# Value products in thirds, the reciprocals' sum as a reduction, and SP's list reordered, in bucketed attention with two MLP layers

## The chip, the cores and the metric

The kernel runs on 1 core of one Trainium2 chip. The metric is the device time of a run in microseconds. A core has five engines with a queue each: TensorE (PE), VectorE (DVE), ScalarE (ACT), GpSimd (POOL) and SyncE (SP), which here only issues DMAs. Engines meet at semaphores, and each works through its own queue in order.

## The reference

Attention in 16 heads (2 x 8, 768 tokens of 64) in which a query sees only keys of its own bucket, and then two MLP layers on 1536 tokens:

```python
q_bits = (q @ proj > 0); k_bits = (k @ proj > 0)        # 6 bits a token
mask = q_bucket[:, None] == k_bucket[None, :]
scores = where(mask, q @ k.T / 8, -1e9)
attn = exp(scores - max); attn = attn / (sum(attn) + 1e-9)
x = attn @ v                                            # heads side by side: [1536, 512]
g1 = where(h > 0, h, exp(min(h, 0)) - 1), h = x @ w_in  # 512 -> 2048 -> 512
g2 = s * relu(h)**2 + b                                 # the second layer, same sizes
```

## The kernel before, in words

fp32 products are made from two parts: a rounded part (`hi`) and a rest (`lo`). Who computes the parts matters here: GpSimd splits q and k (`split_qk`, `L386`), v (`split_v`, `L419` and `L421`), the attention output x (`split_x`, `L404` to `L409`), weights (`split_w`, `L428` and `L430`) and a third of the transposed probabilities (`split_third`, `L394` and `L396`); ScalarE and VectorE split the other two thirds (`pt_hi`, `pt_lo`).

Attention runs over 8 **pairs** of heads, each of 12 **units** k = 0 to 11; a unit is 128 queries of one head against all 768 keys, t = k % 6 is its number in its head. Three units are a **group** g (0 to 3 in a pair), and k % 3 is the `third`. In a unit TensorE computes the scores of the unit after next (`L527`, `L528`), transposes the probabilities of its own (`L541`), and multiplies the group before with v into one PSUM bank `pv_ps` (`times_v`, `L555`, `L556`: 12 matmuls a group, six in each unit with third 1 and 2). VectorE takes the row minimum of the scores (`L797`), ScalarE the exponential with its row sum (`L686`).

The head after the present one is prepared beside this. ScalarE scales and rounds q and k, GpSimd splits them, TensorE multiplies with the hash planes (`signs`, two halves of three matmuls into `prep_ps`, at t = 0), VectorE makes `bits` (`L783`), and at t = 1 and 2 come `counts` and from them the penalty rows (`L792`).

A group's output is **normalised** on VectorE (`L830`): `pv_ps` times the reciprocal row sums, laid out along the free axis. For that layout the reciprocals (`invert`, `L811` and `L813`) go by DMA to DRAM (`put_inv`, `L282`) and come back as a broadcast to all partitions (`get_inv`, `L290`). Normalisation of group g stands at the end of the first unit of group g+2; `pv_ps` is free for the next products only after it. Two normalised groups meet by `move_first` (`L297`) and `move_second` (`L304`, `L305`), DMAs between partitions, and `split_x` adds them and splits the sum.

Nearly all DMAs are in one list, SP's (`pair` in the `sync` block). SP waits for each DMA's semaphores before it issues it, and everything behind stands still meanwhile. A `get_inv` waits for its `put_inv` to land; the third DMA of `copy_q` (`L257`) waits for GpSimd's split of q and k; `load_v` waits for the split of the v before. POOL's list of a pair is: third of group 0, x of the pair before (first half), q and k of the next even head, third 1, x (second half), third 2, v, a weight tile, q and k of the next odd head, third 3, v.

The MLP layers follow, in chunks of 512 tokens.

Of the kernel before, what the change touches and what calls it, by code (L numbers as in the profile page):

```python
# [13 lines left out]
P = 128  # L14
# [27 lines left out]
SIGN, CODE_A, CODE_B = 0, 1, 2  # L42
# [7 lines left out]
C_ID, C_CODE, C_THR, C_ZERO, C_END = 0, P, 2 * P, 2 * P + 1, 2 * P + 1 + HT  # L50
# [34 lines left out]
def build(nc, qk, v, planes_in, consts, w1_in, w1_out, w2_in, w2_out, s2, b2, out, inv_d):  # L85
    ctx = ExitStack()
    with ctx:
# [21 lines left out]
        zeros = cst[:, C_ZERO:C_ZERO + HT]  # L109
# [20 lines left out]
        row_sum = sb("row_sum", [P, UNITS], F32, att)  # L130
# [40 lines left out]
        zeros_ready = sem("zeros_ready")  # L171
        scale_ready = sem("scale_ready")
# [66 lines left out]
        def _(sp):  # L239
# [67 lines left out]
            def pair(i, prev=True, nxt=True, after=True):  # L307
                if prev:
                    put_inv(i, -1)
                    move_second(i - 1, 0)  # L310
                copy_k(2 * i + 1, 1)
                if prev:
                    get_inv(i, -1)
                put_inv(i, 0)
                if prev:
                    move_second(i - 1, 1)
                get_inv(i, 0)
                if nxt:
                    copy_q(2 * i + 2, 0)
                    if after:  # L320
                        load_qk(2 * i + 4, 0)
                put_inv(i, 1)
                move_first(i, 0)
                if nxt:
                    copy_k(2 * i + 2, 0)
                get_inv(i, 1)
                if nxt:
                    load_v(2 * i + 2)
                put_inv(i, 2)
                move_first(i, 1)  # L330
                get_inv(i, 2)
                if nxt:
                    copy_q(2 * i + 3, 1)
                    if after:
                        load_qk(2 * i + 5, 1)
                    load_v(2 * i + 3)
                    load_w(0, i + 1, 0, i + 1)
# [9 lines left out]
            load_v(1)  # L347
            load_qk(3, 1)
            load_w(0, 0, 0, 0)
# [5 lines left out]
            put_inv(PAIRS, -1)  # L355
            move_second(PAIRS - 1, 0)
            get_inv(PAIRS, -1)
# [24 lines left out]
        def _(pool):  # L382
# [5 lines left out]
            def split_third(i, g):  # L388

                G, buf = GROUPS * i + g, g % 2  # L390
                pool.wait_ge(pt_kept, 2 * G + 2)
                pool.nop(nofuse=True)
                src = pt_raw[:].rearrange("p (t c) -> p t c", t=TILES)
                nc.gpsimd.tensor_copy(pt_hi[buf][:, :, 0:P], src).then_inc(third_hi, 1)  # L394
                pool.wait_ge(third_hi, G + 1)
                nc.gpsimd.tensor_tensor(pt_lo[buf][:, :, 0:P], src, pt_hi[buf][:, :, 0:P].bitcast(F32),  # L396
                                        ALU.subtract).then_inc(third_split, 1)
# [86 lines left out]
        def _(pe):  # L484
# [113 lines left out]
            def unit(i, k, more=True):  # L598
# [18 lines left out]
                transpose_probs(i, u, k, 1)  # L617
                if third != 0 and not (first and k < HT):
                    times_v(i, k // HT - 1, range(3) if third == 1 else range(3, TILES))
                if follows and t == SIGN:  # L620
                    buckets_out(2 * head)
                    for n in range(2):
                        signs(head, par, n)
# [22 lines left out]
            for k in range(UNITS):  # L646
                unit(PAIRS - 1, k, more=False)
            hidden(0, 0, 0)
# [23 lines left out]
        def _(act):  # L672
# [9 lines left out]
            def exp(u, k):  # L682

                act.wait_ge(min_done, u + 1)
                wait(act, pt_done, 2 * u - 2)
                nc.scalar.activation(probs[k % 2][:].rearrange("p (n c) -> p n c", n=2), s_ps[k % 2][:, :, 0:HALF],  # L686
                                     ACT.Exp, bias=row_min[:, k:k + 1], scale=-1.0,
                                     accum_out=row_sum[:, k:k + 1]).then_inc(exp_done, 1)
# [41 lines left out]
            nc.scalar.activation(row_sum[:, 0:1], qk_scale[:], ACT.Exp)  # L730
# [47 lines left out]
        def _(dve):  # L778
# [28 lines left out]
            def invert(i, g):  # L807

                G, c = GROUPS * i + g, slice(g * HT, (g + 1) * HT)
                dve.wait_ge(exp_done, HT * G + HT)  # L810
                nc.vector.scalar_tensor_tensor(row_inv[:, c], row_sum[:, c], EPS, zeros, ALU.add, ALU.add).then_inc(sum_done, 1)  # L811
                dve.wait_ge(sum_done, G + 1)
                nc.vector.reciprocal(row_inv[:, c], row_inv[:, c]).then_inc(inv_done, 1)  # L813
# [18 lines left out]
            def unit(i, k, more=True):  # L832
# [4 lines left out]

                if k < UNITS - AHEAD or more:
                    row_minimum(u + AHEAD, (k + AHEAD) % UNITS)
# [4 lines left out]
                if third != 0:  # L844
                    split_lo(i, u, k, 1)
                elif not (first and k < 2 * HT):
                    normalise(i, k // HT - 2)
                if third == 2:
                    invert(i, k // HT)
                if follows and t == SIGN:  # L850
                    write_bits(head)

            nc.vector.memset(pt_hi[0][:, 0, :].bitcast(F32), 0.0).then_inc(zeros_ready, 1)
            dve.wait_ge(planes_landed, 16)
# [15 lines left out]
            for n in range(2):  # L870
                penalty(0, 0, n, pt_ps[n])
            for k in range(AHEAD):
# [73 lines left out]
```

## Time and profile before

| | |
|---|---|
| median of 3 runs (lowest to highest) | 799.93 us (794.26 to 800.75) |
| the profiled execution's own time | 795.12 us |
| its span | 793.3 us |
| TensorE busy | 764.0 us (96%) |
| VectorE busy | 425.5 us (54%) |
| ScalarE busy | 346.2 us (44%) |
| GpSimd busy | 288.4 us (36%) |
| TensorE busy in 400 to 793 us (MLP) | 389.98 of 393.00 us |
| granted TensorE clock | 0.999 |

The shares are means over two stages: attention ends at about 265 us, the MLP layers take the rest. In attention four engines are busy at once; in the MLP layers TensorE alone. A row of the trace gives the start of an instruction and its duration; where an engine stood idle before it, the idle time and what ended it stand in brackets. Matmuls overlap, so their pitch is read from one start to the next.

### The profile page before, as it was taken

How to read it: one execution, taken by the hardware profiler on the slowest of the kernel's cores; microseconds unless marked ns; L12 is line 12 of the kernel's file. 1: busy time of each engine (PE TensorE's matmuls, PEld its weight loads, DVE VectorE, ACT ScalarE, POOL GpSimd, SP SyncE). 2: the span in 40 equal slices, each digit the busy share in tenths (PEclk: the TensorE clock that was granted, in tenths of full speed). 3: DMA queues.
4: the chain of work that ended last, by engine and by line, in shares of the span. 5: the costliest groups of instructions: out<-in, count | busy, mean ns of one | idle time of the engine just before them, and what ended most of it. 6: DMA issues, size and time to landing. Idle time of an engine off the chain costs nothing.

```text
span 793.3 us, 12137 instructions
## 1 busy us (share of the span) xinstructions
PE 764.0 (96%) x3800; PEld 646.8 (82%) x3800; DVE 425.5 (54%) x687; ACT 346.2 (44%) x657; POOL 288.4 (36%) x230
## 2 busy tenths in 40 slices
PE   8989999899899999999999999999999999999998
PEld 6778888788788788888888888888888888888886
DVE  5879889899898567244233433343332432342333
ACT  7978898888887412223222322232121222122221
POOL 3669779678696577000000166670000000000000
PEclk9999999999999999999999999999999999999999
DMA  5567675766655244000000032320000100010001
GB/s 164 108 141 162 151 150 114 175 159 126 133 111 113 51 133 133 0 1 1 1 0 1 0 104 81 106 80 1 1 1 0 53 0 0 0 53 0 0 0 53
DMA packets 46312, 52.77 MB, mean 67 GB/s; under 512 B 8912, under 2 KB 34768, under 8 KB 46288
## 3 DMA queue, kind: packets, MB, share of 16 engines
q1 hardware_dynamic: 46064, 52.13, 26.9%
q10 hardware_dynamic: 224, 0.33, 0.2%
q8 instruction: 14, 0.23, 0.1%
q14 instruction: 10, 0.08, 0.0%
HBM read 32.73 MB, written 3.19 MB: 45 GB/s over the span
## 4 chain that ended last, share of the span: by engine, by line
PE 70%; POOL 13%; issue 8%; DMA 4%; SPq 2%; DVE 1%; POOLq 1%; ACT 0%; ACTq 0%
PE h_ps L575 33%; PE acc L593 33%; DMA w_raw<-x_second 3%; POOL kt L386 2%; POOL pt_hi L394 2%; POOL wa_lo L430 2%; POOL x_other L404 2%; POOL pt_lo L396 1%; POOL v_nat L421 1%; POOL wa_hi L428 1%; PE pt_ps L541 1%; POOL v_nat L419 1%; POOL xt_hi L407 1%; PE pv_ps L555 1%; PE pv_ps L556 1%
## 5 line engine op out<-in xcount | busy, mean ns | idle before, releaser
L763 ACT ACTIVATE r_sb<-h_ps 128x512 f32<-128x512 f32 x96 | 57.4, 598 | 368.0 <-PE h_ps L575 368.0
L901 DVE TENSOR_SCALAR g_sb<-e_sb,sb_scale 128x512 f32<-128x512 f32 x48 | 27.8, 578 | 158.4 <-ACT e_sb L766 158.4
L899 DVE SCALAR_TENSOR_TENSOR g_sb<-e_sb,h_ps 128x512 f32<-128x512 f32 x48 | 33.0, 688 | 135.5 <-ACT e_sb L766 135.1
L797 DVE TENSOR_REDUCE row_min<-s_ps 128x1 f32<-128x768 f32 x96 | 91.5, 954 | 9.9 <-PE s_ps L528 7.1
L686 ACT ACTIVATE probs<-s_ps,row_min 128x768 f32<-128x768 f32 x96 | 86.9, 905 | 13.4 <-DVE row_min L797 12.5
L541 PE MATMUL pt_ps<-cst,probs 128*128 128x128 f32 x576 | 86.0, 276 | 1.8 <-DVE pt_lo L804 1.3
L555 PE MATMUL pv_ps<-pt_hi,v_nat 128*128 128x384 f32 x192 | 69.7, 363 | 18.3 <-DVE x_second L830 11.1
L541 PEld LDWEIGHTS pt_ps<-cst,probs 128*128 128x128 f32 x576 | 67.5, 140 | 12.7 <-issue 6.6
L575 PE MATMUL h_ps<-xt_hi,wa_hi 128*128 (+1 forms) x192 | 74.8, 389 | 0.9 <-issue 0.9
L907 DVE TENSOR_TENSOR g_lo<-g_sb,g_hi 128x512 fp32r<-128x512 f32 x96 | 73.0, 760 | 3.3
L575 PE MATMUL h_ps<-xt_hi,wa_lo 128*128 (+1 forms) x192 | 74.7, 389 | 0.0
L575 PE MATMUL h_ps<-xt_lo,wa_hi 128*128 (+1 forms) x192 | 74.7, 389 | 0.0
L575 PE MATMUL h_ps<-xt_hi,wb_hi 128*128 (+1 forms) x192 | 74.7, 389 | 0.0
L575 PE MATMUL h_ps<-xt_lo,wb_hi 128*128 (+1 forms) x192 | 74.7, 389 | 0.0
L575 PE MATMUL h_ps<-xt_hi,wb_lo 128*128 (+1 forms) x192 | 74.7, 389 | 0.0
L428 POOL CAST wa_hi<-w_raw 128x1024 f32 (+1 forms) x16 | 17.6, 1100 | 151.7 <-PE acc L593 151.7
L804 DVE TENSOR_TENSOR pt_lo<-pt_ps,pt_hi 128x384 fp32r<-128x384 f32 x128 | 67.8, 552 | 4.9 <-ACT pt_hi L674 3.3
L527 PE MATMUL s_ps<-kt,qt 128*128 128x384 f32 x192 | 66.6, 347 | 2.8 <-DMA kt<-kt 1.4
L766 ACT ACTIVATE e_sb<-r_sb 128x512 f32<-128x512 f32 x96 | 60.7, 632 | 10.6
L556 PE MATMUL pv_ps<-pt_lo,v_nat 128*128 128x384 f32 x192 | 64.7, 337 | 0.0
L528 PE MATMUL s_ps<-kt,qt 128*128 128x384 f32 x192 | 64.6, 336 | 0.0
L674 ACT ACTIVATE pt_hi<-pt_ps 128x384 fp32r<-128x384 f32 x128 | 59.5, 494 | 9.4 <-PE pt_ps L541 8.0
(92 smaller groups left out, 1621.5 us busy)
## 6 DMA issues: line engine op xcount, KB each, us to landing
qt<-kt SPq DMA_DIRECT2D x45, 192.0 KB, 4.5
w_raw<-w_in_dram SPq DMA_DIRECT2D x32, 256.0 KB, 2.8
w_raw<-w_out_dram SPq DMA_DIRECT2D x32, 256.0 KB, 2.9
all_inv<-inv_dram SPq DMA_DIRECT2D x32, 192.0 KB, 3.8
raw<-qk_dram SPq DMA_DIRECT2D x15, 384.0 KB, 5.0
raw_v<-v_dram SPq DMA_DIRECT2D x16, 192.0 KB, 3.2
out_dram<-o_sb SPq DMA_DIRECT2D x12, 256.0 KB, 2.1
kt<-kt SPq DMA_DIRECT2D x15, 192.0 KB, 3.0
```

Source lines behind the costliest of these rows:

```text
L527: mm(s_ps[buf][:, n, 0:HALF], q1, kt1[par][:, cols], start=True, stop=False)
L528: last = mm(s_ps[buf][:, n, 0:HALF], q2, kt2[par][:, cols], start=False, stop=True)
L541: last = nc.tensor.transpose(pt_ps[n][:, r * P:(r + 1) * P], probs[k % 2][:, (n * HT + r) * P:(n * HT + r + 1) * P], ident)
L555: mm(pv_ps[:, 0:HALF], v_nat[par][:, kt, :], pt_hi[buf][:, kt, :], start=kt == 0, stop=False)
L556: last = mm(pv_ps[:, 0:HALF], v_nat[par][:, kt, :], pt_lo[buf][:, kt, :], start=False, stop=kt == TILES - 1)
L575: last = mm(bank[:], w[a][:, kt * P:(kt + 1) * P], x[b], start=n == 0, stop=n == 3 * KT - 1)
L593: last = mm(acc[n][:], lhs, rhs, start=f == 0 and j == 0, stop=f == FT - 1 and j == 2)
L686: nc.scalar.activation(probs[k % 2][:].rearrange("p (n c) -> p n c", n=2), s_ps[k % 2][:, :, 0:HALF], ACT.Exp, bias=row_min[:, k:k + 1], s ...
L766: nc.scalar.activation(e[:], r[:], ACT.Square if layer else ACT.Exp, scale=1.0 if layer else -1.0).then_inc(e_done, 1)
L797: nc.vector.tensor_reduce(row_min[:, k:k + 1], s_ps[k % 2][:, :, 0:HALF], AX.XY, ALU.min).then_inc(min_done, 1)
L804: tt(pt_lo[(k // HT) % 2][where], pt_ps[n][:, 0:HALF].rearrange("p (t c) -> p t c", t=HT), pt_hi[(k // HT) % 2][where].bitcast(F32), ALU.s ...
L907: tt(lo[:], g[:], hi[:].bitcast(F32), ALU.subtract).then_inc(g_ready, 1)
```

## The change

Five edits.

1. The value products of a group are made in thirds, four matmuls in each of three units, the last third in the first unit of the group after next (`times_v` with `range(2)`, `range(2, 4)`, `range(4, TILES)`). Normalisation moves from the end of that unit to the start of the unit behind it.
2. The signs' two halves stand in two units: the first at t = 5 of the head before (`SIGN_A`), the second at t = 0 (`SIGN_B`).
3. The sum of row sum and epsilon is a `tensor_reduce` over a pair of columns, the second of which holds epsilon, written once. It was a `scalar_tensor_tensor` with a tile of zeros.
4. Sum and reciprocal stand at the start of the unit with third 2, not at its end.
5. SP's list of a pair has another order, and the loads of v and weights are of the present pair. GpSimd's third waits in addition for the products of the group two before.

```diff
-SIGN, CODE_A, CODE_B = 0, 1, 2
+SIGN_A, SIGN_B, CODE_A, CODE_B = TILES - 1, 0, 1, 2
...
             def pair(i, prev=True, nxt=True, after=True):
                 if prev:
-                    put_inv(i, -1)
-                    move_second(i - 1, 0)
+                    get_inv(i, -1)
                 copy_k(2 * i + 1, 1)
                 if prev:
-                    get_inv(i, -1)
+                    move_second(i - 1, 0)
+                load_v(2 * i + 1)
+                load_w(0, i, 0, i)
                 put_inv(i, 0)
-                if prev:
-                    move_second(i - 1, 1)
                 get_inv(i, 0)
                 if nxt:
                     copy_q(2 * i + 2, 0)
-                    if after:
-                        load_qk(2 * i + 4, 0)
+                if prev:
+                    move_second(i - 1, 1)
+                if after:
+                    load_qk(2 * i + 4, 0)
                 put_inv(i, 1)
-                move_first(i, 0)
+                get_inv(i, 1)
                 if nxt:
                     copy_k(2 * i + 2, 0)
-                get_inv(i, 1)
+                move_first(i, 0)
+                put_inv(i, 2)
                 if nxt:
                     load_v(2 * i + 2)
-                put_inv(i, 2)
-                move_first(i, 1)
                 get_inv(i, 2)
                 if nxt:
                     copy_q(2 * i + 3, 1)
-                    if after:
-                        load_qk(2 * i + 5, 1)
-                    load_v(2 * i + 3)
-                    load_w(0, i + 1, 0, i + 1)
+                move_first(i, 1)
+                if after:
+                    load_qk(2 * i + 5, 1)
+                put_inv(i, 3)
...
             def split_third(i, g):
 
                 G, buf = GROUPS * i + g, g % 2
+                wait(pool, pv_done, G - 1)
+                pool.nop(nofuse=True)
                 pool.wait_ge(pt_kept, 2 * G + 2)
...
                 transpose_probs(i, u, k, 1)
+                if third == 0 and not (first and k < 2 * HT):
+                    times_v(i, k // HT - 2, range(4, TILES))
                 if third != 0 and not (first and k < HT):
-                    times_v(i, k // HT - 1, range(3) if third == 1 else range(3, TILES))
-                if follows and t == SIGN:
-                    buckets_out(2 * head)
-                    for n in range(2):
-                        signs(head, par, n)
+                    times_v(i, k // HT - 1, range(2) if third == 1 else range(2, 4))
+                if follows and t == SIGN_B:
+                    if first and k == 0:
+                        signs(head, par, 0)
+                    signs(head, par, 1)
+                if more and t == SIGN_A:
+                    buckets_out(2 * head + 2)
+                    signs(head + 1, 1 - par, 0)
...
-                nc.vector.scalar_tensor_tensor(row_inv[:, c], row_sum[:, c], EPS, zeros, ALU.add, ALU.add).then_inc(sum_done, 1)
+                nc.vector.tensor_reduce(row_inv[:, c], row_sum[:, c, :], AX.X, ALU.add).then_inc(sum_done, 1)
...
+                if third == 1 and not (first and k < 2 * HT):
+                    normalise(i, k // HT - 2)
+                if third == 2:
+                    invert(i, k // HT)
                 if k < UNITS - AHEAD or more:
                     row_minimum(u + AHEAD, (k + AHEAD) % UNITS)
...
                 if third != 0:
                     split_lo(i, u, k, 1)
-                elif not (first and k < 2 * HT):
-                    normalise(i, k // HT - 2)
-                if third == 2:
-                    invert(i, k // HT)
-                if follows and t == SIGN:
+                if follows and t == SIGN_B:
                     write_bits(head)
```

SP's queue, the first part of a pair in the loop, before (`L282` is the put of the reciprocals, `L290` the broadcast, `L304` and `L305` the second move, `L264` the k copy, `L254` to `L257` the q copies):

```order
L282 DMA inv_dram<-row_inv 128x3
...
L304 DMA x_other<-x_second 64x384
L305 DMA w_raw<-x_second 64x384
...
L264 DMA kt_1<-kt_1 64x768
...
L290 DMA all_inv<-inv_dram 128x384
...
L282 DMA inv_dram<-row_inv 128x3
...
L304 DMA x_other<-x_second 64x384
L305 DMA w_raw<-x_second 64x384
...
L290 DMA all_inv<-inv_dram 128x384
L254 DMA qt_0<-kt_0 64x768
L255 DMA qt_0<-kt_0 64x768
L257 DMA qt_0<-kt_0 64x768
```

The same part now, with the new line numbers (`L284` put, `L292` broadcast, `L306` and `L307` second move, `L266` k copy, `L256` to `L259` q copies, `L270` load of v, `L275` and `L276` of weights):

```order
L292 DMA all_inv<-inv_dram 128x384
...
L266 DMA kt_1<-kt_1 64x768
...
L307 DMA w_raw<-x_second 64x384
...
L270 DMA raw_v<-v_dram 128x384
...
L276 DMA w_raw<-w_out_dram 128x512
...
L284 DMA inv_dram<-row_inv 128x3
...
L292 DMA all_inv<-inv_dram 128x384
L256 DMA qt_0<-kt_0 64x768
L257 DMA qt_0<-kt_0 64x768
L259 DMA qt_0<-kt_0 64x768
...
L307 DMA w_raw<-x_second 64x384
```

The first put now stands at the end of the pair before; the loads of v and weights stood there and are now behind the first second-move; the other second-move was ahead of the broadcast of group 0 and is now behind that broadcast and the q copies.

VectorE's queue, the units t=0 and t=1 at the head of the loop, before:

```order
L797 TENSOR_REDUCE row_min<-s_ps 128x1
...
L830 TENSOR_TENSOR x_second<-pv_ps,all_inv 128x384
...
L783 TENSOR_SCALAR bits<-prep_ps 44x384
...
L797 TENSOR_REDUCE row_min<-s_ps 128x1
...
L804 TENSOR_TENSOR pt_lo<-pt_ps,pt_hi 128x3x128
```

and now (`L804` is the row minimum, `L837` normalisation, `L811` the rest of the transposed probabilities):

```order
L804 TENSOR_REDUCE row_min<-s_ps 128x1
...
L790 TENSOR_SCALAR bits<-prep_ps 44x384
...
L837 TENSOR_TENSOR x_second<-pv_ps,all_inv 128x384
...
L804 TENSOR_REDUCE row_min<-s_ps 128x1
...
L811 TENSOR_TENSOR pt_lo<-pt_ps,pt_hi 128x3x128
```

Normalisation went from ahead of `bits` (and of its wait for the signs) to behind it, in the unit t=1.

## Rows read from the trace of the kernel before

**Rows 1.** Windows: start:end and length; busy us of PE, PEld, DVE, ACT, POOL; clock, DMA share, GB/s.
```profile
150.00:190.00 40.00, 35.08 (x225) 31.70 (x224) 35.54 (x57) 32.38 (x69) 32.39 (x29) 1.00 0.62 141
```

**Rows 2.** Waits of TensorE over the span: us in total, times, longest.
```profile
PE pv_ps L555 <- DVE x_second L830: 11.1, 7, 1.9
PE pv_ps L555 <- DVE w_raw L830: 7.1, 6, 1.7
```

**Rows 3.** Timeline of TensorE: start, us, engine, line, operation [idle before].
```profile
158.12 0.34 PE L527 MATMUL s_ps<-kt,qt 128*128 128x384 f32 x1
...
163.78 0.34 PE L527 MATMUL s_ps<-kt,qt 128*128 128x384 f32 x1
...
165.06 0.44 PE L527 MATMUL s_ps<-kt,qt 128*128 128x384 f32 x1
...
168.03 0.41 PE L555 MATMUL pv_ps<-pt_hi,v_nat 128*128 128x384 f32 x1 [1.34 <-DVE w_raw L830]
...
169.15 0.34 PE L527 MATMUL s_ps<-kt,qt 128*128 128x384 f32 x1
...
173.93 0.34 PE L527 MATMUL s_ps<-kt,qt 128*128 128x384 f32 x1
```

**Rows 4.** Timeline of VectorE (bits) and of TensorE (first MLP matmul).
```profile
45.49 0.55 DVE L783 TENSOR_SCALAR bits<-prep_ps 44x384 bf16<-44x384 f32 x1
...
158.32 0.55 DVE L783 TENSOR_SCALAR bits<-prep_ps 44x384 bf16<-44x384 f32 x1
...
239.22 0.54 DVE L783 TENSOR_SCALAR bits<-prep_ps 44x384 bf16<-44x384 f32 x1
...
265.35 0.47 PE L575 MATMUL h_ps<-xt_hi,wa_hi 128*128 128x512 f32 x1 [0.88 <-issue]
```

**Rows 5.** Timeline of VectorE; last, line L811's durations (ns, min/median/max).
```profile
164.44 1.79 DVE L811 SCALAR_TENSOR_TENSOR row_inv<-row_sum,cst 128x3 f32<-128x3 f32 x1
...
167.23 0.65 DVE L830 TENSOR_TENSOR w_raw<-pv_ps,all_inv 128x384 f32<-128x384 f32 x1
...
175.18 0.94 DVE L797 TENSOR_REDUCE row_min<-s_ps 128x1 f32<-128x768 f32 x1
...
179.99 0.56 DVE L804 TENSOR_TENSOR pt_lo<-pt_ps,pt_hi 128x384 fp32r<-128x384 f32 x1
...
183.47 0.68 DVE L830 TENSOR_TENSOR x_second<-pv_ps,all_inv 128x384 f32<-128x384 f32 x1 [0.99 <-DMA all_inv<-inv_dram]
...
L811 DVE SCALAR_TENSOR_TENSOR row_inv<-row_sum,cst x32: 152/644/2165, 21.8 to 264.5; 128x3 f32<-128x3 f32 x32
```

**Rows 6.** Timeline of GpSimd.
```profile
163.81 2.39 POOL L430 TENSOR_TENSOR wa_lo<-w_raw,wa_hi 128x1024 f32 x1 [0.17 <-POOL wa_hi L428]
166.76 1.82 POOL L386 TENSOR_TENSOR kt<-raw,kt 128x768 fp32r<-128x768 f32 x1 [0.56 <-ACT kt L674]
...
180.35 1.01 POOL L404 TENSOR_TENSOR x_other<-w_raw,x_other 128x384 f32<-128x384 f32 x1 [3.77 <-DMA w_raw<-x_second]
...
183.44 1.84 POOL L386 TENSOR_TENSOR kt<-raw,kt 128x768 fp32r<-128x768 f32 x1
...
187.93 1.03 POOL L404 TENSOR_TENSOR x_other<-w_raw,x_other 128x384 f32<-128x384 f32 x1
...
198.85 1.81 POOL L386 TENSOR_TENSOR kt<-raw,kt 128x768 fp32r<-128x768 f32 x1 [0.21 <-ACT kt L674]
```

**Rows 7.** Timeline of SP: start and length of the issue, not of the transfer.
```profile
62.02 0.51 SPq L282 DMA_DIRECT2D inv_dram<-row_inv  x1
...
66.30 0.32 SPq L290 DMA_DIRECT2D all_inv<-inv_dram  x1
...
176.27 0.60 SPq L305 DMA_DIRECT2D w_raw<-x_second  x1
```

**Rows 8.** Line L282 (the put), 60 to 255 us.
```profile
DMA to landing us min/median/max: 1.8/3.3/5.3
```

**Rows 9.** Line L305 (the second move), 60 to 255 us.
```profile
DMA to landing us min/median/max: 2.1/2.5/4.7
```

More of the change, by code:

```diff
@@ L47 @@
 SIGN_ROWS = BIT_ROWS + 2 * BITS
-C_ID, C_CODE, C_THR, C_ZERO, C_END = 0, P, 2 * P, 2 * P + 1, 2 * P + 1 + HT
+C_ID, C_CODE, C_THR, C_END = 0, P, 2 * P, 2 * P + 1
 def constants():
@@ L108, in build @@
         onehot_bias = cst[BUCKETS:P, C_THR:C_THR + 1]
-        zeros = cst[:, C_ZERO:C_ZERO + HT]
         top, low = slice(0, DH), slice(DH, P)
@@ L129, in build @@
         pt_lo = [sb(f"pt_lo{n}", [P, TILES, HALF], F32R, att) for n in range(2)]
-        row_sum = sb("row_sum", [P, UNITS], F32, att)
+        row_sum = sb("row_sum", [P, UNITS, 2], F32, att)
         row_min = sb("row_min", [P, UNITS], F32, att)
@@ L171, in build @@
         zeros_ready = sem("zeros_ready")
+        eps_ready = sem("eps_ready")
         scale_ready = sem("scale_ready")
@@ L346, in _ @@
             copy_q(1, 1)
-            load_v(1)
             load_qk(3, 1)
-            load_w(0, 0, 0, 0)
             pair(0, prev=False)
@@ L354, in _ @@
             pair(PAIRS - 1, nxt=False, after=False)
-            put_inv(PAIRS, -1)
+            get_inv(PAIRS, -1)
             move_second(PAIRS - 1, 0)
-            get_inv(PAIRS, -1)
             move_second(PAIRS - 1, 1)
@@ L647, in _ @@
                 unit(PAIRS - 1, k, more=False)
+            times_v(PAIRS, -2, range(4, TILES))
             hidden(0, 0, 0)
@@ L687, in exp @@
                                      ACT.Exp, bias=row_min[:, k:k + 1], scale=-1.0,
-                                     accum_out=row_sum[:, k:k + 1]).then_inc(exp_done, 1)
+                                     accum_out=row_sum[:, k, 0:1]).then_inc(exp_done, 1)
             def split_hi(i, u, k, n):
@@ L729, in _ @@
             act.wait_ge(scale_ready, 1)
-            nc.scalar.activation(row_sum[:, 0:1], qk_scale[:], ACT.Exp)
+            nc.scalar.activation(row_sum[:, 0, 0:1], qk_scale[:], ACT.Exp)
             act.wait_ge(k0_in, 16)
@@ L845, in unit @@
                     split_lo(i, u, k, 1)
-                elif not (first and k < 2 * HT):
-                    normalise(i, k // HT - 2)
-                if third == 2:
-                    invert(i, k // HT)
-                if follows and t == SIGN:
+                if follows and t == SIGN_B:
                     write_bits(head)
             nc.vector.memset(pt_hi[0][:, 0, :].bitcast(F32), 0.0).then_inc(zeros_ready, 1)
+            nc.vector.memset(row_sum[:, :, 1:2], EPS).then_inc(eps_ready, 1)
             dve.wait_ge(planes_landed, 16)
@@ L871, in _ @@
                 penalty(0, 0, n, pt_ps[n])
+            dve.wait_ge(eps_ready, 1)
             for k in range(AHEAD):
```

## The prediction, made before the changed kernel was run

> **What bounds the kernel now.** I read the windows first. In the MLP stages TensorE is busy without a gap (the table above), so nothing is to be won there. In 150 to 190 us, inside the attention loop, it is busy 35.08 of 40.00 us, at a granted clock of 1.00, and VectorE 35.54, so that two engines are near their limit [rows 1]. The list of TensorE's waits says for whom: the value products wait for the normalisation (`L830`), 11.1 us in 7 waits and 7.1 us in 6 [rows 2]. So at most some 20 us are at stake, all in attention.
>
> Then one pair of heads, in order of time. TensorE starts unit t=1 at 158.12, t=3 at 163.78, t=4 at 165.06, t=5 at 169.15 and the next t=1 at 173.93 [rows 3]. That is 2.83 us for each of t=1 and t=2, 1.28 for t=3, 4.09 for t=4 and 2.39 for each of t=5 and t=0. In t=4 the products start at 168.03 after 1.34 us of waiting; without the wait that unit would last as t=5 does, so it holds 1.70 us of stall. Six units without stall are 2 x 2.83 + 1.28 + 3 x 2.39 = 14.1 us, a pair 28.2 us. The pair as it is: `bits` at k=0 stands at 45.49 in pair 1 and at 239.22 in pair 7 [rows 4], six pairs of 32.3 us.
>
> Why is the normalisation late? VectorE's rows show two reasons [rows 5]. In the half around 166 us the three-column sum starts at 164.44 and lasts 1.79 us, to 166.23; GpSimd's `L430` runs from 163.81 to 166.20 [rows 6]. The same instruction took 152 ns at its shortest [rows 5]. So it waits for GpSimd's instruction to end, and normalisation stands behind it. In the other half VectorE waits 0.99 us before 183.47 for the broadcast of the reciprocals [rows 5]: there the SP queue is late.
>
> GpSimd comes third. From one split of q and k for an odd head to the next its rows go: end at 168.58 (166.76 + 1.82), sum of x at 180.35, second sum at 187.93, next split ends at 200.66 [rows 6]. That is 32.1 us a round, the pair's own length. Of these it waits for the move of `x_second` before 180.35: `L305` issued at 176.27, landed some four microseconds later [rows 6, 7].
>
> **The change, part by part.** I cost three bounds on a pair and take the longest.
>
> (1) TensorE. The matmuls are the same ones, moved: t=1 and t=2 lose two of six products, t=3 (and t=0) gain them, half of the signs goes from t=0 to t=5. A product matmul is issued every 0.17 us (2.39 us for the four scores, six transposes and six products of t=5). Their sum stays 14.1 a half, 28.2 a pair. Normalisation starts when the products of a group end, and the next group's stand behind a unit's scores and transposes, 1.28 us (the t=3 of now) against its 0.65 [rows 3, 5]. The stall of t=4 goes: 4.1 us a pair. If this were the only bound: 6 x (32.3 - 28.2) = 25 us.
>
> (2) VectorE. The sum as a reduction has one SBUF operand. Normalisation also has one (the other is in PSUM), and at 167.23 it took its usual 0.65 us inside GpSimd's 166.76 to 168.58 [rows 5, 6]. So I take 0.15 us, the shortest of the old form; the ends are 0.15 and its median of 0.64 [rows 5]. Writing epsilon once, and the wait for it, lie in the start-up beside the first loads and cost nothing; there is no cover to lose later. But order matters. After the change t=1 does `bits`, then normalisation, then the row minimum, and t=1 and t=2 together give TensorE only 2 x (2.83 - 0.35) = 4.96 us. VectorE needs, from the minimum of t=1 to the end of the last `pt_lo` of t=2, 180.55 - 175.18 = 5.37 us [rows 5]. Adding: `bits` starts 0.2 us into t=1 (158.32 against 158.12 [rows 3, 4]) and takes 0.5, normalisation 0.6, then 5.37 and 0.28 for sum and reciprocal: 6.9 us after t=1 began. The second transposes of t=3 want that result at 4.96 + 1.0 = 6.0. So a new wait of about 1 us a half: 15.2 a half, 30.5 a pair.
>
> (3) The ring through GpSimd and the SP queue. SP waits in order, so a moved DMA also moves what is behind it. I count from the end of the odd head's split, X = 0. SP issues three DMAs (`L257`, first move of x, load of q and k), some 0.6 us each, and reaches the put of the reciprocals at 2.0. The next entry, its own broadcast, waits for the put to land. Puts landed in 1.8 to 5.3 us, median 3.3 [rows 8]; the one of 62.02, right behind such a load, let its broadcast go at 66.30, 4.3 us later [rows 7]. I take 4.0, between the two, nearer to the like case: 6.0. Then broadcast, k copy and the two moves, half a microsecond each: `L305` issued at 7.5. The moves land in 2.1 to 4.7, median 2.5 [rows 9]; with a broadcast and a copy ahead I take 2.9, so GpSimd starts x at 10.5. It was 11.8 (180.35 - 168.58): this place gains 1.3. Then 4.93 us of GpSimd work as now (180.35 to 185.28, 183.44 + 1.84 [rows 6]) to the even head's split, 15.4. Meanwhile SP has issued the v and w loads (9.8), the put of group 0 (10.1, landing 3.4: 13.5) and its broadcast, and stands in the three q copies, whose third needs that split: 15.5. Only behind it comes the second move, issued at 16.7, landed at about 3.0: 19.7. Now the second sum of x starts 187.93 - 185.28 = 2.7 us after that split, without waiting for a DMA; then it would start 4.3 after. That loses 1.7. From there to the next X is 12.5 (187.93 to 200.66, less 0.2 waited [rows 6]). Round: 19.8 + 12.5 = 32.3 us. Before, the same sum is 32.1.
>
> So the ring, and not TensorE, is the longest: **32.3 us a pair, as now**, and the signs, which now stand a unit earlier, wait for GpSimd's split in place of the products waiting for normalisation. Pair 0 has no moves of x and stays. Pair 1 enters the ring with the first place alone: -1. Five rounds of +0.2 give 1. Pair 7 has no split left to wait for: from its `bits` to the first MLP matmul, now 26.1 us [rows 4], it needs 2 x 2.48 + 3.0 (t=3 with the lag) + 8 x 2.04 (2.39 less two products) + 0.7 for the last products, 25.0: -1. **Sum: -1 us.** The MLP stages follow unchanged; their weight loads hang on the last x as now.
>
> The profiled execution is 795.12 us (span 793.3); the median of the three runs is 799.93. The sum gives 794 against the first and 799 against the second; the runs span 794 to 801, so I forecast the middle, **797**. A rival's change counts from 798.
>
> One rule to weigh here. The put took 3.3 us at the median and 4.3 behind a load [rows 7, 8]. The Trainium skill, "DMA: Bandwidth & Descriptors", section "Anatomy of one DMA — SWDGE (gpsimd) path", gives a fixed part of about 2.0 us plus bytes over 436 GB/s, measured on the other issuing path; by it, an estimate, the put would land in 2.0 and a move in 2.2 us, the ring would fall under bound (2), and the forecast would be that of rival A. The trace is against the put's part: only its minimum of 1.8 us agrees.
>
> **Rivals.** A measurement of this kernel tells about 1% (8 us) from no change.
>
> A, *the ring does not bind.* With the shortest rows (put 1.8, move 2.1) `L305` is issued at 5.3 and lands at 7.4, within the 8.0 us that GpSimd fills with other work there (168.58 to 176.58, where its 3.77 us of waiting begin [rows 6]); at the second place 3.4 against 2.7. The round of 32.1 less 3.8 and 0.2 of waiting plus 0.7 is 28.8, under 30.5, so VectorE binds: 6 x (30.5 - 32.3) = -11, with pair 7 -12: 786. For it: the loads that stood ahead of the moves are now behind them. Against: the medians, and DMA engines that are busy for 0.62 of this window [rows 1]. Chance 0.28, with the cases where the ring falls in between.
>
> B, *neither binds*: VectorE's lag is absorbed, because its waits shift. -25: 773. The rows of t=1 and t=2 show VectorE gapless, against it. 0.07.
>
> C, *slower*: the ring binds harder. The place is the second move, which the change puts behind the broadcast that waits for the put of group 0, and behind three q copies. With a put of 4.7 us behind the loads of v and w (between 4.3 [rows 7] and the 5.3 at most [rows 8]) and a move of 4.7 [rows 9], SP is at the copies at 15.3, `L305` goes out at 17.7 and lands at 22.4; the round is 34.9 us, and 5 x 2.8 - 2 gives +12: 810. For it: three more DMAs and a landing stand ahead of this move than now. Against: the v and w loads no longer meet it. It is slower by over 1% from a round of 34.1 us on. Chance 0.19; rounds of 32.5 to 34.1 stay in the forecast's band.
>
> D, *the reduction still waits for GpSimd* (0.64 us): 0.5 more a half in VectorE's chain, bound (2) becomes 31.5, still under 32.3. It alters only A, to 792. Chance 0.05, inside the others.
>
> **Numbers.** Forecast (change within +-1%) 0.46; faster by over 1% 0.35 (A, B); slower by over 1% 0.19 (C). Range 784 to 809: from just under A to just under C's price; B lies below it, and half of C above.
>
> **What the new profile would show.** Step 1: no wait of `pv_ps` products for normalisation. Step 2: the reduction at 0.15 us, and waits of `pt_ps` transposes for `pt_lo` of about 1 us, twelve or more. Step 3: `prep_ps` sign matmuls waiting for GpSimd's split of q and k, 1 to 2 us in each pair; GpSimd waiting for the moves at both sums of x; `bits` of k=0 still 32 us apart. If instead the signs never wait and the marks stand 30.5 us apart, step 3 was wrong.

## The result, and the profile after

| | before | after |
|---|---|---|
| median (lowest to highest), 4 runs each | 798.07 us (794.26 to 800.75) | 809.41 us (807.40 to 812.16) |
| profiled execution, its span | 795.12, 793.3 | 810.82, 809.0 |
| ratio after / before, 95% interval | | 1.0148 [1.0089, 1.0207] |

The kernel became 1.5% slower, 0.4 us above the top of the range. Rival C happened: the ring through GpSimd and SP binds harder. All of it is in the attention loop. `bits` at k = 0, timeline of VectorE after (start, us):

```profile
47.15 0.55 DVE L790 TENSOR_SCALAR bits<-prep_ps 44x384 bf16<-44x384 f32 x1 [0.91 <-PE prep_ps L502]
...
186.45 0.55 DVE L790 TENSOR_SCALAR bits<-prep_ps 44x384 bf16<-44x384 f32 x1 [0.92 <-PE prep_ps L502]
```

The mark of pair 7 stands at 255.41 and the first MLP matmul at 281.15. Against [rows 4]: the first mark is 1.7 us later, six pairs take 208.3 us and not 193.7 (34.7 a pair for 32.3), pair 7 takes 25.7 for 26.1, and the MLP stages 527.9 in both. Together 15.7 us, the difference of the two spans.

Work per 40 us, after, columns as in [rows 1]: VectorE lost 5.8 us of busy time there, at the same granted clock.

```profile
150.00:190.00 40.00, 34.74 (x216) 29.80 (x214) 29.74 (x53) 31.26 (x65) 30.04 (x27) 1.00 0.58 129
```

TensorE's waits after (total, times, longest). The waits for normalisation of [rows 2] are gone; the signs wait for GpSimd's split, the transposes for VectorE:

```profile
PE prep_ps L498 <- POOL kt L385: 14.0, 12, 1.7
PE pt_ps L542 <- DVE pt_lo L811: 12.0, 29, 0.6
PE s_ps L528 <- DMA kt<-kt: 4.0, 5, 1.4
```

SP's own waits from 50 to 260 us, after. SP hardly waits for the reciprocals any more (once, 0.3 us); it waits for puts to land, for the split (ahead of the third q copy) and for v:

```profile
SPq L290 <- DMA inv_dram<-row_inv: 64.1, 18, 5.3
SPq L259 <- POOL kt L385: 22.6, 10, 3.3
SPq L270 <- POOL v_nat L422: 21.4, 6, 4.6
SPq L284 <- DVE row_inv L820: 0.3, 1, 0.3
```

The same view of before (`L302`: second move, `L268`: load of v):

```profile
SPq L282 <- DVE row_inv L813: 27.5, 18, 3.4
SPq L288 <- DMA inv_dram<-row_inv: 23.2, 14, 4.2
SPq L302 <- DVE x_second L830: 19.6, 7, 3.6
SPq L268 <- POOL v_nat L421: 17.7, 12, 3.0
```

So before, SP mostly stood waiting for events of other engines that were still to come; after, it is mostly the landing of its own puts that holds it, and it is the one that is late: GpSimd's waits for the second moves grew from 37.3 to 57.9 us over the span. One round after, GpSimd's timeline (as [rows 6]): X, the end of the odd head's split, is 181.13 + 1.81 = 182.94.

```profile
181.13 1.81 POOL L385 TENSOR_TENSOR kt<-raw,kt 128x768 fp32r<-128x768 f32 x1
...
194.68 1.01 POOL L405 TENSOR_TENSOR x_other<-w_raw,x_other 128x384 f32<-128x384 f32 x1 [4.82 <-DMA w_raw<-x_second]
...
197.79 1.82 POOL L385 TENSOR_TENSOR kt<-raw,kt 128x768 fp32r<-128x768 f32 x1
...
205.22 1.01 POOL L405 TENSOR_TENSOR x_other<-w_raw,x_other 128x384 f32<-128x384 f32 x1 [2.93 <-DMA w_raw<-x_second]
...
215.85 1.80 POOL L385 TENSOR_TENSOR kt<-raw,kt 128x768 fp32r<-128x768 f32 x1
```

SP's timeline of the same round (as [rows 7]): third q copy, put, its broadcast, second move; then put of group 0, broadcast, third q copy, second move.

```profile
182.97 0.46 SPq L259 DMA_DIRECT2D qt<-kt  x1
...
184.89 0.33 SPq L284 DMA_DIRECT2D inv_dram<-row_inv  x1
188.28 0.32 SPq L292 DMA_DIRECT2D all_inv<-inv_dram  x1
...
190.12 0.60 SPq L307 DMA_DIRECT2D w_raw<-x_second  x1
...
192.72 0.33 SPq L284 DMA_DIRECT2D inv_dram<-row_inv  x1
197.44 0.33 SPq L292 DMA_DIRECT2D all_inv<-inv_dram  x1
...
199.64 0.46 SPq L259 DMA_DIRECT2D qt<-kt  x1
...
200.91 0.59 SPq L307 DMA_DIRECT2D w_raw<-x_second  x1
```

| from X, us | predicted | measured |
|---|---|---|
| put issued | 2.0 | 1.95 |
| `L307` issued (first place) | 7.5 | 7.2 |
| sum of x starts | 10.5 | 11.7 |
| even head's split ends | 15.4 | 16.7 |
| `L307` issued (second place) | 16.7 | 18.0 |
| second sum starts | 19.7 | 22.3 |
| next X | 32.3 | 34.7 |

The steps between hold within 0.3 us, but for the two landings of the moves: 4.6 us from issue to sum for 3.0, and 4.3 for 3.0. The landing of single moves, of before (first the one of 176.27, then of 184.75) and of after (190.12, 200.91):

```profile
DMA to landing us min/median/max: 3.9/3.9/3.9
DMA to landing us min/median/max: 2.1/2.1/2.1
```
```profile
DMA to landing us min/median/max: 4.4/4.4/4.4
DMA to landing us min/median/max: 4.2/4.2/4.2
```

The median of [rows 9] mixed two places that differ. In 140 to 220 us the first landed in 3.9 to 4.7 us, the second in 2.1 to 2.2. Over the whole loop the first place varied more: 2.2 us at 112.90, 4.7 at 207.80.

The chain of waits, 150 to 225 us, after, shares by line:

```profile
by line: DMA w_raw<-x_second 22.8%; issue 21.9%; DMA inv_dram<-row_inv 20.1%; POOL kt L385 7.3%; POOL x_other L405 4.0%; SPq L306 3.3%; POOL wa_hi L429 2.8%; SPq L259 2.6%; POOL pt_hi L395 2.2%; POOL xt_hi L408 2.1%; SPq L266 1.9%; SPq L292
```

The landings of puts and moves hold 43% of the chain. Of VectorE and TensorE nothing is among its costliest lines.

### The profile page after: what moved, and what is told of

It reads as the page before. It is cut to its first block, busy times and chain, and to the rows that moved or that the text cites. A ratio compares the mean times of both kernels' runs of the same rounds, so it can differ in the third digit from the quotient of the medians.

```text
span 809.0 us, 12158 instructions
## 1 busy us (share of the span) xinstructions
PE 769.8 (95%) x3800; PEld 643.8 (80%) x3800; DVE 406.1 (50%) x688; ACT 344.8 (43%) x657; POOL 287.7 (36%) x230
## 4 chain that ended last, share of the span: by engine, by line
PE 67%; DMA 11%; POOL 8%; issue 7%; SPq 4%; DVE 1%; POOLq 1%; ACT 0%; ACTq 0%; DVEq 0%
PE h_ps L576 32%; PE acc L594 32%; DMA w_raw<-x_second 6%; DMA inv_dram<-row_inv 4%; POOL kt L385 3%; POOL x_other L405 2%; SPq L306 1%; POOL wa_hi L429 1%; POOL pt_hi L395 1%; SPq L259 1%; POOL xt_hi L408 1%; POOL pt_lo L397 1%; DMA planes_raw<-planes_dram 0%; SPq L299 0%; PE pt_ps L542 0%
## 5 line engine op out<-in xcount | busy, mean ns | idle before, releaser
L804 DVE TENSOR_REDUCE row_min<-s_ps 128x1 f32<-128x768 f32 x96 | 91.4, 953 | 30.9 <-PE s_ps L529 30.8
L542 PE MATMUL pt_ps<-cst,probs 128*128 128x128 f32 x576 | 89.7, 278 | 13.2 <-DVE pt_lo L811 12.0
L556 PE MATMUL pv_ps<-pt_hi,v_nat 128*128 128x384 f32 x192 | 72.3, 376 | 0.2 <-POOL v_nat L422 0.2
L811 DVE TENSOR_TENSOR pt_lo<-pt_ps,pt_hi 128x384 fp32r<-128x384 f32 x128 | 67.8, 552 | 9.2 <-ACT pt_hi L681 7.8
```

Source lines behind the costliest of these rows:

```text
L542: last = nc.tensor.transpose(pt_ps[n][:, r * P:(r + 1) * P], probs[k % 2][:, (n * HT + r) * P:(n * HT + r + 1) * P], ident)
L556: mm(pv_ps[:, 0:HALF], v_nat[par][:, kt, :], pt_hi[buf][:, kt, :], start=kt == 0, stop=False)
L804: nc.vector.tensor_reduce(row_min[:, k:k + 1], s_ps[k % 2][:, :, 0:HALF], AX.XY, ALU.min).then_inc(min_done, 1)
L811: tt(pt_lo[(k // HT) % 2][where], pt_ps[n][:, 0:HALF].rearrange("p (t c) -> p t c", t=HT), pt_hi[(k // HT) % 2][where].bitcast(F32), ALU.s ...
```

## The experiments

Ratios are to the kernel before on the same chip, with a 95% interval. "A pair" is the distance of the `bits` marks of pairs 1 and 7, divided by six, in one profiled run. Expectations in us are on the scale of the result above (before 798, changed 809); on the chips of the experiments before took 799 to 805 us at the median.

| kernel | ratio | a pair, us |
|---|---|---|
| changed | 1.0148 [1.0089, 1.0207] | 34.7 |
| changed, SP's old list | 0.9867 [0.9823, 0.9911] | 31.7 |
| before, new list alone | 1.0233 [1.0185, 1.0280] | 35.4 |
| second move ahead | 1.0004 [0.9978, 1.0030] | 33.6 |
| signs together | 1.0161 [1.0116, 1.0205] | 35.4 |
| broadcasts later | 1.0101 [1.0052, 1.0150] | 34.6 |
| loads later | 1.0162 [1.0110, 1.0213] | 34.9 |
| list by events | 0.9798 [0.9750, 0.9846] | 30.4 |
| before, reduction alone | 0.9894 [0.9865, 0.9923] | 32.0 |
| gates away, broadcasts early | 0.9924 [0.9890, 0.9958] | 32.8 |
| list by events, edit 4 undone | 0.9801 [0.9747, 0.9854] | 31.2 |
| the same, products 2, 3, 1 | 0.9793 [0.9739, 0.9846] | 31.1 |
| before, edit 3, list by events | 0.9889 [0.9835, 0.9944] | 32.7 |

**The clock in the ratios.** The kernel before ran at mean granted clocks of 0.987 to 1.000 on these chips, and its time went with the clock: on the chip of the list by events from 796.65 us at 1.000 to 804.47 at 0.991. The list by events ran at 1.000 every time. So part of some ratios is the clock and not the order of the work; its own 2.0% is 1.7% against the two runs of before with 1.000 on that chip (796.65 and 798.51). In the profiled runs the clock fell in attention alone: 0.95 in 50 to 150 us in before with the new list, 0.93 with the loads later, but 1.00 in every one from 250 us on. These two profiled runs (0.989 over the span) show pairs that are a little too long. Why the clock fell in some runs and not in others is not shown.

**Which edit costs.** First, edit 5 undone in the changed kernel: `pair` and the list's start as in before.

> The changed kernel with SP's old list (edit 5 undone, edits 1 to 4 kept). Ring theory (the round X to X through GpSimd and SP sets the pair: 34.7 us now, 32.1 before): the second sum of x no longer waits for its move, the round goes back to 32 to 32.5 us and the time to 796 to 801 us. Rival (products in thirds and signs a unit earlier cost the time through VectorE's lag and the wait of the signs): the list is not the cause, the time stays within 3 us of 809.

It is 1.3% faster than before, more than the ring theory had, and 2.8% faster than the changed kernel. (A part of the 1.3% may be the clock: it ran at 1.000, before on that chip at 0.989 to 0.998.) Two moves of one round, issued at 177.97 and 185.54, landed in

```profile
DMA to landing us min/median/max: 2.3/2.3/2.3
DMA to landing us min/median/max: 2.1/2.1/2.1
```

So edits 1 to 4 gain, and edit 5 costs more than they do. The reverse, before with edit 5 alone:

> The kernel before with the new list of SP alone (edit 5). Ring theory: the round is that of the changed kernel, 34 to 35 us, and the time 806 to 812 us, although the signs stand where they stood. Rival (edits 1 and 2 are the cause): the list in itself costs nothing, 795 to 801 us.

The new list costs 2.3% by itself, more than expected, and 2.8% beside the other edits; the two intervals overlap. TensorE waited 12.2 us in 50 to 250 us for the k copy (before: 1.4):

```profile
PE s_ps L524 <- DMA kt<-kt: 12.2, 6, 2.8
```

**Which entry of the list.** The second move went back ahead of the broadcast and the q copies:

```diff
                 put_inv(i, 0)
+                if prev:
+                    move_second(i - 1, 1)
                 get_inv(i, 0)
                 if nxt:
                     copy_q(2 * i + 2, 0)
-                if prev:
-                    move_second(i - 1, 1)
```

> The changed kernel with one entry of SP's list moved: the second half's second move stands between the put of group 0 and its broadcast, as before, and no longer behind the q copies. Ring theory: its 2.9 to 3.3 us of waiting at the second sum of x go, the round becomes 31.5 to 32 us, and six rounds give 16 us: 791 to 796 us. Rival (the landings of all moves are slower because of the loads behind them, wherever they stand): about a third of that, 803 to 806 us. Rival of edits 1 and 2: 809.

The second sum no longer waits, but the first waits up to 7.2 us, and only 1.4% of the 2.8% comes back, less than the ring theory had. Rival C's place is about half of what the list costs. The move lands faster there too (2.1 us at 192.97 for 4.2), so this run does not part the wait ahead of it from its landing.

The signs in one unit again (edit 2 undone):

```diff
                 if follows and t == SIGN_B:
-                    if first and k == 0:
-                        signs(head, par, 0)
+                    buckets_out(2 * head)
+                    signs(head, par, 0)
                     signs(head, par, 1)
-                if more and t == SIGN_A:
-                    buckets_out(2 * head + 2)
-                    signs(head + 1, 1 - par, 0)
```

> The changed kernel with both halves of the signs back at t = 0 (edit 2 undone). Ring theory: TensorE is not in the ring, so the 14.0 us of sign matmuls waiting for GpSimd's split turn into other waits and the time stays, 806 to 811 us. Rival (the early signs are a new wait that costs its own length): the 14 us go, 795 to 798 us.

No gain. The 14.0 us for which the early signs wait are a symptom of the ring and not a cost of their own.

Broadcasts (`get_inv`) moved two to five DMAs behind their puts, so that SP does not stand while they land:

```diff
...
                 put_inv(i, 0)
-                get_inv(i, 0)
                 if nxt:
                     copy_q(2 * i + 2, 0)
+                get_inv(i, 0)
...
```

> The changed kernel; in SP's list each broadcast of the reciprocals stands one entry further behind its put (k copies, q copies or the load of v between them), nothing else moves. Theory P (the new list puts each put directly ahead of its own broadcast, and SP, in order, serves four landings of 4 to 5 us a pair standing still, 88 us in all): SP's waits for puts fall under 50 us, the round from 34.7 to 32 us or less, the time by 12 to 16 us against the changed kernel, a ratio of 0.995 to 1.000 to the kernel before. Rival L (the moves land late, 4.3 us, because of the loads that follow them): little changes, a ratio of 1.010 to 1.016. Rival M (only the place of the second half's second move counts): it stays behind the q copies, so 1.010 to 1.016 too.

From 50 to 250 us SP's waits for puts fell from 60.9 us to 24.8, as theory P had it, but the time did not, and the waits for the split ahead of the third q copy rose from 19.3 us to 38.3:

```profile
SPq L259 <- POOL kt L383: 38.3, 11, 3.9
SPq L290 <- DMA inv_dram<-row_inv: 24.8, 11, 3.9
```

A wait taken out of an ordered list went to the next entry that waits for the ring. Landings of puts alone are not the cause. The loads of v and w, moved behind the second move:

```diff
-                load_v(2 * i + 1)
-                load_w(0, i, 0, i)
                 put_inv(i, 0)
...
+                load_v(2 * i + 1)
+                load_w(0, i, 0, i)
                 put_inv(i, 1)
```

> The changed kernel with the loads of v and weights taken from behind the first second-move and put ahead of the put of group 1. Rival L: that move and the put behind it land in 2.5 to 3 us and the round falls by 2 to 3 us, a ratio of 0.995 to 1.002 to the kernel before. Theory P: the serial landings stay, the loads now stand in another place of the same list; the ratio stays within 1.008 to 1.016.

The second place's move (201.05) landed fast again, the first's (190.27) did not, and the time stayed. TensorE's waits for the k copy rose from 4.0 to 11.6 us in 50 to 250 us, and GpSimd waited 9.4 us for TensorE's products, so one fast landing did not shorten the pair:

```profile
DMA to landing us min/median/max: 4.5/4.5/4.5
DMA to landing us min/median/max: 2.3/2.3/2.3
```

**All gates at once.** `copy_q` is cut in two, so that the waiting third copy can stand behind the move; broadcasts stand later behind their puts:

```diff
 def pair(i, prev=True, nxt=True, after=True):
-    if prev:
-        get_inv(i, -1)
     copy_k(2 * i + 1, 1)
     if prev:
+        get_inv(i, -1)
         move_second(i - 1, 0)
...
     put_inv(i, 0)
-    get_inv(i, 0)
     if nxt:
-        copy_q(2 * i + 2, 0)
+        copy_q_hi(2 * i + 2, 0)
     if prev:
         move_second(i - 1, 1)
+    get_inv(i, 0)
+    if nxt:
+        copy_q_lo(2 * i + 2, 0)
+    put_inv(i, 1)
     if after:
         load_qk(2 * i + 4, 0)
-    put_inv(i, 1)
-    get_inv(i, 1)
     if nxt:
         copy_k(2 * i + 2, 0)
+    get_inv(i, 1)
     move_first(i, 0)
     put_inv(i, 2)
     if nxt:
         load_v(2 * i + 2)
+        copy_q_hi(2 * i + 3, 1)
+    move_first(i, 1)
     get_inv(i, 2)
+    put_inv(i, 3)
     if nxt:
-        copy_q(2 * i + 3, 1)
-    move_first(i, 1)
+        copy_q_lo(2 * i + 3, 1)
     if after:
         load_qk(2 * i + 5, 1)
-    put_inv(i, 3)
```

> Edits 1 to 4 with a list of SP's that has the entries at their times: every broadcast behind other work of its put, the second half's second move between the two early q copies and the third, which waits for GpSimd. Theory P with the ring: neither GpSimd nor SP binds, VectorE's lag (bound 2) does, 30.5 us a pair: a ratio of 0.978 to 0.985 to the kernel before, and the sign matmuls wait for GpSimd no more. Rival (the changed places of products and signs have a cost of their own, as rival edits 1 and 2): not under the 0.987 of the old list.

783.91 us (782.91 to 784.38) beside 799.22 for before on that chip: 2.0% faster, and 3.5% faster than the changed kernel. The marks of `bits` stand 15.2 us apart in each half. SP waits for ScalarE, TensorE and the reciprocals, and for the split of v (7.9 us), but for no split of q and k; its longest waits from 50 to 250 us:

```profile
SPq L256 <- ACT kt L691: 33.6, 12, 3.5
SPq L272 <- PE prep_ps L512: 25.3, 12, 3.3
SPq L292 <- DVE row_inv L830: 11.5, 8, 2.2
SPq L278 <- POOL v_nat L432: 7.9, 6, 1.6
```

Only one wait of TensorE is listed for these 200 us:

```profile
PE pt_ps L552 <- DVE pt_lo L821: 7.5, 13, 0.6
```

and the chain of 150 to 225 us runs through TensorE and VectorE:

```profile
by line: issue 15.8%; PE pt_ps L552 15.4%; DVE pt_lo L821 13.4%; PE pv_ps L566 8.4%; PE pv_ps L567 8.4%; PE s_ps L538 6.5%; PE s_ps L539 6.3%; DMA all_inv<-inv_dram 5.5%; DVE row_min L814 5.0%; DVE kt L809 4.5%; PE prep_ps L512 1.9%; PE pre
```

To part gates from landings, the same cut copies, with every move ahead of the waiting copy, but every broadcast at its place in the changed kernel again (groups 0 and 1 directly behind their puts, group 2 ahead of the q copies, the last group first in `pair`). Against the list by events:

```diff
...
                 put_inv(i, 0)
+                get_inv(i, 0)
                 if nxt:
                     copy_q_hi(2 * i + 2, 0)
                 if prev:
                     move_second(i - 1, 1)
-                get_inv(i, 0)
                 if nxt:
                     copy_q_lo(2 * i + 2, 0)
...
```

> The changed kernel in which only the third q copy, the one that waits for GpSimd's split, stands behind the entries that do not need it: behind the second half's second move and the load of q and k, and on the odd side behind the first move and the put of group 3. Every broadcast still follows its own put. Theory G (the ring's two gates: moves and the put stand behind a wait for GpSimd): the gates are gone, so the pair falls from 34.7 to under 31.5 us, ratio 0.980 to 0.990 to the kernel before. Theory P (the serial landings are what counts): about 60 us of SP standing for puts remain, and the pair stays over 33 us, ratio 1.000 to 1.008.

It lies between the two theories: 2.2% of the 3.5% come from taking the moves and the put of group 3 out from behind the third q copy. The other 1.3% come from the places of the broadcasts (and of one load of q and k); with them SP stood waiting for puts for 78.1 us in 24 waits, and 3.2 us in the list by events (50 to 250 us).

**The reduction by itself**, in the kernel before (edit 3, with the column of epsilon that it needs):

```diff
...
-nc.vector.scalar_tensor_tensor(row_inv[:, c], row_sum[:, c], EPS, zeros, ALU.add, ALU.add).then_inc(sum_done, 1)
+nc.vector.tensor_reduce(row_inv[:, c], row_sum[:, c, :], AX.X, ALU.add).then_inc(sum_done, 1)
...
```

> The kernel before with the sum as a reduction alone (edit 3). The reduction takes 0.15 us and the 7.1 us of products waiting for the normalisation of w_raw go or shrink to 2. Ring theory: the ring of 32.1 us stays and the freed time turns into other waits, ratio 0.996 to 1.001. Rival (what TensorE waits less is gained in full): -7 us, 0.990 to 0.993.

It gains 1.1%, where the ring theory had next to nothing. Of the two waits of [rows 2], that of 7.1 us is down to 0.2 in 50 to 250 us, and the other stays:

```profile
PE pv_ps L556 <- DVE x_second L831: 11.3, 7, 2.4
PE pv_ps L556 <- DVE w_raw L831: 0.2, 1, 0.2
```

The profiled runs show only 1.5 us of it over six pairs; the profiled run of before, at 795.12, was near the fast end of its runs (794 to 811 us over the chips). The ratio is the firmer number, and it isn't the clock: at 1.000 it took 787.77 to 788.53 us (three runs), and before 796.65 and 798.51 on that chip, 1.2%.

**Can it be made better still?** Edit 4 undone under the list by events (`invert` at the unit's end), then also the products of a group shared out as two, three and one of its six tiles:

```diff
-times_v(i, k // HT - 2, range(4, TILES))
+times_v(i, k // HT - 2, range(5, TILES))
...
-times_v(i, k // HT - 1, range(2) if third == 1 else range(2, 4))
+times_v(i, k // HT - 1, range(2) if third == 1 else range(2, 5))
```

> The kernel of the last study with the list by event times, and sum and reciprocal back at the end of the unit with third 2 (edit 4 undone). Bound 2 (VectorE from bits to the last pt_lo of t = 2, 15.2 us a half): 0.28 us leave that chain, a half becomes 14.9, fourteen halves give 4 us: ratio 0.974 to 0.976 against 0.980. Rival (the later put makes the broadcast late again, or another engine already binds): 0.979 to 0.985.

> As the kernel with sum and reciprocal later, and the products split 2, 3, 1 over the three units in place of 2, 2, 2. Bound 2: two matmuls move from behind VectorE's lag in t = 3 to before it in t = 2, 0.35 us a half more: 14.6, ratio 0.968 to 0.972. Rival (TensorE's own 14.1 us plus GpSimd's 27 to 28 us a pair bind first): no less than 0.974.

Neither gains; for both the rival holds. The ratios are level with 0.9798, but before ran at 0.987 to 0.997 on that chip and slower than on the other, and by their pairs (31.2 and 31.1 us for 30.4) both are slower than the list by events. TensorE's wait for `pt_lo` shrank as wanted, to 2.9 us in the second, but SP waits for the reciprocals 43.0 us where it was 11.5:

```profile
PE pt_ps L552 <- DVE pt_lo L821: 2.9, 13, 0.2
```
```profile
SPq L292 <- DVE row_inv L830: 43.0, 24, 5.3
```

Later reciprocals gate the list again. That a list retimed for them would gain was not tried. Last, before with the reduction and the list by events, so that only edits 1, 2 and 4 are missing:

> The kernel before with the reduction (edit 3) and the list by event times; products stay six and six, signs stay together, so edits 1, 2 and 4 are not in it. If these edits are what frees TensorE from normalisation, its waits of pv_ps remain at 1 us or more a unit and the ratio is 0.980 to 0.990. Rival (with the reduction and the right list normalisation is in time anyway, and TensorE keeps 2.83 us in t = 1 and t = 2 for VectorE): 28.5 to 29.5 us a pair, ratio 0.962 to 0.970.

0.9889, as with the reduction alone: for the kernel before, the better list brings nothing. Edits 1, 2 and 4 beside it bring 0.9% (0.9798 against 0.9889; the intervals overlap a little, and this kernel ran at 0.991 to 0.998). On its own chip and at 0.998 it took 795.50 us, and the kernel with edits 1 and 2 in addition 789.72, 0.7% less. The ratio fell where expected, but not by the wait that was expected: no product waits for the normalisation. That now stands waiting for the broadcast (18.3 us of VectorE's time, 50 to 250 us) ahead of `bits`, and TensorE waits for `bits`:

```profile
PE prep_ps L517 <- DVE bits L791: 14.5, 12, 2.9
```

In its profiled run the clock was 0.991, so its 32.7 us a pair are a little too long beside the others.

## Why the prediction was wrong, by its own steps

- **Step 1, TensorE.** Right. No product waits for the normalisation. Whether the bound itself is 28.2 us a pair no run shows, since none got there. In the list by events, unit t = 4 had no wait and took 2.05 us (176.77 to 178.82), where the sum has 2.04.
- **Step 2, VectorE.** The reduction takes 0.15 us, beside GpSimd or not, in all 32 instructions:

```profile
L818 DVE TENSOR_REDUCE row_inv<-row_sum x32: 146/149/152, 20.5 to 279.2; 128x3 f32<-128x6 f32 x32
```

  The old form's median was 0.64 [rows 5]. The bound of 15.2 us a half was exact where nothing else bound: 15.19 in the kernel with the list by events. There the wait came in the form that was named, at the second transposes of t = 3: that unit took 2.85 us (173.92 to 176.77), 0.8 more than t = 4, of which 0.58 is listed as the wait. In the changed kernel the form was another: about two waits a half, of 0.6 at most (29 waits, 12.0 us).
- **Step 3, the ring.** The mechanism, its places and the order were right, and this is **the step that failed: the two landings of the moves, taken at 2.9 and 3.0 us, were 4.4 and 4.2.** With them the ring's own sum is 32.3 + 1.5 + 1.2, less the 0.3 by which `L307` went out earlier: 34.7, the pair that was measured. For the first, the case most like it stood in the profile: the move of 176.27 landed in 3.9 us, which the prediction told as "some four microseconds" and then priced at 2.9, from a median over both places. For the second, the same median leaned on the 2.1 us of a place in the list that the change took away.
- **The ends of the loop.** The first mark came 1.7 us later, where the sum had nothing; no run was made for the cause. Pair 7 took 25.7 us, where the sum had 25.0.
- **The put.** Taken at 4.0; SP stood 3.4 us (184.89 to 188.28) and 4.7 us (192.72 to 197.44). The second is hidden behind the wait for the split, as predicted. The Trainium skill's rule ("DMA: Bandwidth & Descriptors", section "Anatomy of one DMA — SWDGE (gpsimd) path") gave 2.0 for the put and 2.2 for a move by its fit for the other issuing path. The two moves shown of the kernel with the old list agree with it (2.1, 2.3), but others of its first place took up to 4.5, and those of after (4.2, 4.4) don't. The same page, section "Latency and other measured facts", has DRAM access at 0.2 us on average and 2 us at high load; the puts' spread after (3.0 to 5.7 us) is wider than that.
- **Rival A**, that the ring doesn't bind: refuted for this list, true for the list by events (30.4 us a pair; it had 30.5). **B**: no run came near. **C**: happened, at its place, with 34.7 for 34.9 a pair and +15.7 us in the profiled runs, +11.3 in the medians, for +12. Its chance of 0.19 was too small: the medians that spoke against it were those of landings without the new neighbours. That its 34.9 came so near is in part luck: its long put came (4.7 us) but was hidden behind the wait for the split, and what made SP late there was the first move, which C had left at 2.9. **D**: refuted.
- **Edits 1 to 4 together** were given nothing as long as the ring bound. With the old list they gain 1.3%, and the reduction alone gains 1.1. So in the kernel before the ring was not the only bound: its 32.1 us a round [rows 6] could follow the pair's length as well as set it, and the prediction took it for the cause. That is argued from these gains; no run parts the two, and the chain of before in 150 to 225 us speaks for the ring: the lines at its head are GpSimd's and the second moves'.

**What stays open**: why a move lands in 2.1 us or in 4.4. At the second place it was slow where a broadcast stood ahead and the loads of v and w some 9 us before (4.2), and faster with the loads moved (2.3) or with the broadcast behind (2.7 in the list by events, at 179.36). But it was 3.1 in the kernel with the broadcasts later (199.87), with those loads some 10 us ahead and a broadcast directly ahead. At the first place it was 3.9 in before and 2.3 with the same neighbours in the kernel with the old list, which neither explains. And how much of the ring's cost in the kernel with the list alone comes from the k copy.

## What to carry to other kernels

A queue that issues in order and waits ahead of each entry is a list of gates: before moving an entry, write down what each entry ahead of it waits for, and ask whether that event depends on the entry itself by way of another engine; such a ring, counted from one event to its next occurrence, gives the time of a loop. Entries in order of their events means that those whose event comes late go behind all that could go at once, if need be by cutting a helper in two. And price a DMA in a ring by the single landing with the same neighbours, not by a median over places. Even that is a range: one place of one list gave 2.2 to 4.7 us here, so work the sum out at both ends. Last, before you compare ratios of kernels, compare the granted clocks of their runs and of the kernel before beside them.

## What the runs showed of the hardware

- A `tensor_reduce` of 128x6 took 146 to 152 ns 32 times out of 32 beside a busy GpSimd; the form with two inputs in SBUF took 152 to 2165 ns for the same result, and one that was looked at ended with GpSimd's instruction [rows 5, 6]. The Trainium skill, "SBUF — State Buffer", section "SBUF: two separate sides", says that a VectorE instruction with two SBUF inputs and a GpSimd one that reads SBUF exclude each other for their whole length; the trace agrees.
- The same move, with the same bytes, landed in 2.1 to 6.6 us in these kernels (6.6 at 252.13 with the second move ahead), and a put of 1.5 KB in 3.0 to 5.7 us in after, from 60 to 255 us. In a ring this counts in full.
